# Attention scores computed in 64 by 64 tiles of TensorE instead of 64 by 128

**Trace summary.** The page is one execution under the profiler, slowest core; times in us unless marked ns, Lnnn a source line. Parts: engine busy times, 40 slices in busy tenths (PEclk is TensorE's granted clock), DMA queues, the critical chain, the costliest instruction groups (busy, mean ns, idle before and its releaser), DMA issues.

```text
span 528.3 us, 8868 instructions
## 1 busy us (share of the span) xinstructions
PE 515.8 (98%) x2980; PEld 426.1 (81%) x2981; DVE 276.4 (52%) x459; ACT 202.2 (38%) x329; POOL 72.9 (14%) x80
## 2 busy tenths in 40 slices
PE   8999999999999999999999999999999999999994
PEld 8887888888878888887888887878888888778883
DVE  7777444443422222254566465836574849882331
ACT  1445443433422222253343353127273638752120
POOL 8860000000000000000000200311212232221000
PEclk9999999999999999999999999999999999999998
DMA  8973323221200000271232426243756647931000
GB/s 328 406 289 101 120 83 117 79 80 64 97 1 0 2 0 1 93 266 40 81 119 83 156 84 236 65 153 128 261 161 230 219 182 243 351 147 27 20 20 2
DMA packets 27220, 67.85 MB, mean 128 GB/s; under 512 B 3312, under 2 KB 3312, under 8 KB 27188
## 3 DMA queue, kind: packets, MB, share of 16 engines
q1 hardware_dynamic: 24404, 59.30, 32.4%
q0 software_dynamic: 2640, 7.61, 4.1%
q10 hardware_dynamic: 144, 0.52, 0.2%
HBM read 59.02 MB, written 9.44 MB: 130 GB/s over the span
## 4 chain that ended last, share of the span: by engine, by line
PE 95%; DVE 1%; issue 1%; DVEq 1%; POOL 0%; ACT 0%; POOLq 0%
PE bank L1154 25%; PE bank L1239 25%; PE bank L1332 17%; PE bank L1319 15%; PE bank L1128 5%; PE bank L1139 3%; PE bank L1202 2%; PE bank L1192 1%; PE bank L1266 1%; PE bank L1214 1%; PE bank L1165 1%; DVE wexp L1092 1%; DVE h2T L966 0%; DVEq L1092 0%; DVEq L1101 0%
## 5 line engine op out<-in xcount | busy, mean ns | idle before, releaser
L1154 PE MATMUL bank<-x,win 128*128 128x512 f32 x576 | 139.3, 392 | 0.0
L1239 PE MATMUL bank<-wout,hsplit 128*128 128x512 f32 x576 | 137.4, 389 | 0.0
L1239 PEld LDWEIGHTS bank<-wout,hsplit 128*128 128x128 f32 x576 | 108.1, 188 | 22.4
L1154 PEld LDWEIGHTS bank<-x,win 128*128 128x128 f32 x576 | 107.3, 188 | 22.6 <-issue 0.3
L1332 PE MATMUL bank<-wexp,h2T 128*128 (+1 forms) x384 | 96.4, 399 | 2.3 <-DVE h2T L966 2.3
L1319 PE MATMUL bank<-wexp,xsT 128*128 (+1 forms) x384 | 94.9, 395 | 0.7 <-DVE xsT L905 0.7
L1319 PEld LDWEIGHTS bank<-wexp,xsT 128*128 128x128 f32 x384 | 70.6, 188 | 15.0 <-DVE xsT L905 1.1
L1332 PEld LDWEIGHTS bank<-wexp,h2T 128*128 128x128 f32 x384 | 69.8, 188 | 15.5 <-issue 2.7
L920 DVE TENSOR_TENSOR hsplit<-sq_h,hsplit 128x512 fp32r<-128x512 f32 x48 | 33.3, 693 | 79.0 <-ACT hsplit L624 78.8
L624 ACT CAST hsplit<-sq_h 128x512 fp32r<-128x512 f32 x48 | 29.8, 621 | 87.8 <-PE bank L1239 81.8
L915 DVE TENSOR_TENSOR sq_h<-bank,relu_h 128x512 f32<-128x512 f32 x48 | 33.1, 690 | 57.5 <-ACT relu_h L615 57.5
(11 more groups left out here) (183 smaller groups left out, 387.8 us busy)
## 6 DMA issues: line engine op xcount, KB each, us to landing
raw_e<-in_moe_w SPq DMA_DIRECT2D x64, 512.0 KB, 4.6
kv_n<-in_kv_rows SPq DMA_DIRECT2D x12, 512.0 KB, 7.0
qk_t<-in_qk_cols SPq DMA_DIRECT2D x11, 512.0 KB, 6.7
raw_in<-in_moe_w_in SPq DMA_DIRECT2D x16, 256.0 KB, 2.9
raw_out<-in_moe_w_out SPq DMA_DIRECT2D x16, 256.0 KB, 2.6
x_rows<-y_sb SPq DMA_DIRECT2D x12, 256.0 KB, 2.7
x_early<-y_sb SPq DMA_DIRECT2D x8, 256.0 KB, 2.9
qk_t<-in_qk_cols ACTq DMA_DIRECT2D x1, 512.0 KB, 3.4
```

Source lines behind the costliest of these rows:

```text
L1154: last = nc.tensor.matmul(bank[kt % 2][:, :], win[:, kt, a, j, :], x[:, blk, c, j, :], start=(j == 0 and (a, c) == THREE[0]), stop=(j == J ...
L1239: last = nc.tensor.matmul(bank[4 + r][:, :], hsplit[:, kt % 2, a, r * P:(r + 1) * P], wout[:, kt, c, :], start=(kt == 0 and (a, c) == THRE ...
```

**Old kernel.**

| what | value |
|---|---|
| time, median of 3 runs | 530.94 us (530.9 to 531.03) |
| the profiled execution's own time | 530.03 us |
| its span in the trace | 528.3 us |
| PE (matmul) busy | 515.8 us, 98% of the span, 2980 records |
| PEld (weight load) busy | 426.1 us, 81% |
| VectorE, ScalarE, GpSimd busy | 276.4, 202.2, 72.9 us |
| granted TensorE clock, mean | 0.997 of full speed |

**Reference program.**

```python
B, H, S, D = 2, 8, 768, 64
for b in range(S // block):
    qb, kb, vb = (q[:, :, sl], k[:, :, sl], v[:, :, sl])
    intra = einsum('bhic,bhjc->bhij', qb, kb) * Dmask          # scores, masked and decayed
    intra = einsum('bhij,bhjd->bhid', intra, vb)               # AV product
    inter = einsum('bhid,bhde->bhie', qb * lam_pow, kv_state)  # inter product
    out[:, :, sl] = intra + inter
    kv_state = lam_block * kv_state + einsum('bhsd,bhse->bhde', kb * rev_pow, vb)
x = relu(out_rows @ w_in) ** 2 @ w_out
# then for each token the expert with the largest gate logit:
#   out = gate * sigmoid * (relu(x @ w1[e]) @ w2[e])
```

**Change tried.** Each score product, 64 rows (the head's dimension) by 128 columns (the keys), is split into two of 64 by 64, one for each half of the keys. Each writes its half of the partitions of the same PSUM bank, and both stream the same 128 queries. A unit has 16 score products in place of 8. The order puts the four quarters of the array next to each other, as in the loop at L1189 to L1192.

```diff
                 for g in range(PAIRS):
-                    for r in range(2):
-                        rows = slice(r * D, (r + 1) * D)
-                        last = nc.tensor.matmul(bank[score_bank(sl, r, first)][:, g * C:(g + 1) * C], qk_t[rows, sl, 1, g, :],
-                                                qk_t[rows, sl, 0, g, :], start=True, stop=True)
+                    for half in range(2):
+                        keys = slice(half * D, (half + 1) * D)
+                        for r in range(2):
+                            rows = slice(r * D, (r + 1) * D)
+                            last = nc.tensor.matmul(bank[score_bank(sl, r, first)][keys, g * C:(g + 1) * C],
+                                                    qk_t[rows, sl, 1, g, keys], qk_t[rows, sl, 0, g, :], start=True, stop=True)
                 last.then_inc(qk_ok, 1)
```

**Estimate beforehand.** TensorE was taken to bound the kernel from end to end. Nine units at 0.24 us (2.2) plus 0.3 for three others gave 2.5 us, of which 2.3 was kept: 530.94 - 2.3 = 528.6 us, range 527.6 to 531.6.

**Effect.** Change in run time: +0.6%.

The changed kernel takes 534.2 us (median of 6 runs, 532.7 to 534.92) against 530.92 for the kernel before, a ratio of 1.006, 95% interval 1.0046 to 1.0073: 3.3 us slower. The profiled execution has a span of 532.5 us against 528.3.

What follows compares the result with a forecast made beforehand.

Steps and rivals of the forecast that it cites:

- 0.24 us per unit: Attention loop, first score to first inter product: 1.09 us shrinks to 0.85, in nine units together 2.2 us.
- My 59 ns: Old scores' start interval on TensorE: 16 records spanning 1.16 us, one lasting 0.272; inter products start every 26 ns.
- the array drains: Between scores and inter products: 0.14 us gap read as draining when tile shape changes; goes once both share a shape.
- nothing else should take over as the limit: Attention loop: DVE masks scores about 2.4 us before their AV products start, so TensorE stays the limit.
- The counter-case: Attention loop: long quarter-tile runs go slower, 32 records take 1.20 us, 0.11 more per unit, 532.3 us; slower 0.21.
- 0.3 us for the three units: The three of 12 attention units without an inter group behind their scores gain only the closer pace, 0.3 us together.

**Why the prediction was wrong.**

**The main cause.** The forecast was 2.3 us faster, 528.6 us; measured are 3.3 us slower, 534.2, because TensorE ran out of code: the traces and runs above all fit that reading. Queue 8 brings packets of 16,384 bytes, and I take one to hold about 125 matmul records, as lie between stalls (124 and 126). The change raised a unit of attention from 64 to 80 records and shortened it from 3.17 to 2.96 us, so that a block lasts 4.6 us in place of 6.2. With data filling the DMA (a share of 0.78 to 1.03 from 20 to 40 us), the next block came 4.3 to 6.7 us after the last one came into use, and PE stood still at five block ends, 5.7 us in all. Each of these stalls ended 1.29 to 1.38 us after the end of a code packet. With only a quarter of the reloaded data, the same products stalled once, for 0.7 us, ran at 2.96 us per unit after that, and the kernel took 530.2 us (531.05 with the old scores). With 16 records that nothing uses put ahead, the stalls that remained moved 15 and 16 records earlier.

In the kernel before, no block end shows a stall; in the changed one a block end cost up to 1.65 us.

**The gain was right in size, not in its parts.** I forecast 0.24 us per unit: 0.10 from records that start every 26 ns instead of 59, and 0.14 from one wait at the change of tile shape that falls away. Measured is 0.21 us. The records do start every 27 ns, but each does half the work: a step of four took 109 ns, one of two in 64 by 128 tiles 112, so the closer pace is worth 0.015 us. My 59 ns held the slow start of a group (213 ns to its second step). About 0.20 us come from the beginnings of groups and the change of shape; that the sum fits is in part luck. With quarter tiles in two of four head pairs, the change of shape lay among the scores, it again cost 208 ns from step to step, and the unit stayed at 3.16 us.

That the change of shape costs time the traces bear out: from scores to inter products it is 209 ns from step to step where the shape changes (before) and 109 where it doesn't (after), 0.10 us of the 0.14. That the array drains meanwhile was the prediction's reading; no trace shows what it does in that time.

**The step that failed** is "nothing else should take over as the limit". I looked for it among data and engines that wait for one another, above all VectorE's masks, which had 2.4 us to spare. The code's own supply was not in the sum. The page before showed it (queue 8, 20 packets), and the packets in that trace start 5.6 to 6.0 us apart in the attention (20.14, 25.69, 31.70 and 37.49 us). The term that was missing is 5.7 us of stalls; with the slow restarts behind them they cost 6.1 us in the profiled execution, against a gain of 2.0.

**The counter-case named the wrong mechanism.** I put slower down to quarter tiles that can't hold their pace over a long run, 532.3 us. With a quarter of the reloaded data, 48 such records in a row, scores and inter products, ran at their pace in every unit behind the one stall. The time was on that side, for another reason.

**The start gave nothing.** I counted 0.3 us for the three units without inter products behind their scores. The AV products started at 8.74 us, as before (8.77), and the scores before the first stall at 13.13, as before (13.14): VectorE was busy for 4.97 of the 5 us from 5 to 10 us, and again from 10 to 15, in both kernels. That the first two units' scores ended 1.0 us sooner came from the clock, which is recorded as full from 4.5 us on in the changed kernel's trace and from 6.6 on in the other; PE then waited 0.94 us for VectorE's first mask.

**What stays open.** How long a block takes under traffic varies: 4.3 to 6.7 us in the changed kernel, up to 6.8 with two of four pairs in quarter tiles, whose blocks of 5.5 us were late too. In the kernel before, no block came late. An estimate from its trace: counted in records, its block ends fall at about 17.5, 23.8, 30.1 and 36.2 us, and their packets ended at 14.64, 21.06, 26.77 and 32.82; with 1.35 us from a packet's end to its first record, they were 1.4 to 2.0 us ahead, and a block that is used up 1.6 us sooner takes most of that away. What holds a packet up, the number of loads queued before it or the share of an engine that it gets, the runs don't tell: the one that limited the loads in flight starved the products of data (545.55 us). Nor is it shown how the stalls vary from run to run: the traces are of one execution each, and the changed kernel's times reach from 532.7 to 534.92 us.

**What to carry to other kernels.**

Splitting a product into more, smaller ones cost code here: 192 more PE records (3172 against 2980) and a 21st packet of 16,384 bytes. Count the records per microsecond that the new shape makes, and compare the time of a block (here about 125 records) with what a block takes to come in that stage (here 4.3 to 6.7 us, with a DMA share of 0.78 to 1.03 from 20 to 40 us). A wait marked "issue" in the middle of a group, at equal distances counted in records whatever the operation, was the sign of it here (124, 126, 248 and 125 records); the end times of the instruction queue's packets, 1.29 to 1.38 us before the stalls' ends, fitted it. Quarter tiles paid where they stood beside other work of the same shape and the code kept up: 0.21 us per unit, nearly all of it at the beginnings of groups and not in the pace. And before a difference in the first microseconds is put down to a change, look at when the clock rose in either trace: 4.5 and 6.6 us here.

**What the runs showed of the hardware.**

- One f32 product left two weight loads and two matmuls (96 score products before: 192 and 192). Queue 8, marked "instruction", carried packets of 16,384 bytes in every run; stalls came 124 to 126 such pairs apart, or twice that (248, 250), so with one packet for 125 pairs a pair takes some 131 bytes, an estimate.
- A packet of this queue took about 1.0 us on the DMA (0.91 to 1.08 in the five that ended a stall in the changed kernel). The first record behind the stall started 1.28 to 1.41 us later in twelve of the fourteen stalls with an idle mark, over five runs; it was 1.54 and 1.77 in the first stalls with a quarter and half of the reloads.
- With all, half and a quarter of the reloads, at DMA shares of 0.87, 0.61 and 0.34 from 20 to 40 us, the stalls were 5.7, 3.0 and 0.7 us, in one execution each.
- Four 64 by 64 tiles side by side took a step of four f32 records every 109 ns (changed kernel), two 64 by 128 tiles a step of two every 112 ns (before). Where the shape changed from 64 by 128 to 64 by 64, the step took 209 ns (before) or 208 (two of four pairs), and the first step behind the change 160.
- In the five executions whose granted clock is recorded as full only from 6.6 us or later, most of TensorE's first score records lasted 417 or 418 ns before it and 269 to 272 behind it; in the other three most lasted 268 to 273 from the first group on. Full clock is recorded from between 4.4 and 7.8 us on in the eight executions.
